# Expert rows kept as two fp16 halves and loaded by DMA transpose in the second layer

**Profiler page.** The page is one execution under the profiler, slowest core; times in us unless marked ns, Lnnn a source line. Parts: engine busy times, 40 slices in busy tenths (PEclk is TensorE's granted clock), DMA queues, the critical chain, the costliest instruction groups (busy, mean ns, idle before and its releaser), DMA issues. The chain is left out here.

```text
span 2786.7 us, 79268 instructions
## 1 busy us (share of the span) xinstructions
PE 2592.2 (93%) x21956; PEld 2246.2 (81%) x21957; DVE 1634.3 (59%) x5417; ACT 1138.8 (41%) x2732; POOL 758.5 (27%) x715
## 2 busy tenths in 40 slices
PE   7878748999999999999999949999999999999997
PEld 4555547888888888888888838888888888888886
DVE  6877565777787877777878723333333333333332
ACT  1545553545454544454555413333333333333332
POOL 0688751222222222222222201111111111111111
PEclk9888758999999999999999979999999999999999
DMA  7454662222222222222221351111111111111110
GB/s 294 167 174 146 235 195 74 77 75 79 78 79 74 76 73 76 76 79 78 78 73 61 138 202 49 46 50 45 49 47 45 49 49 45 51 45 49 46 45 18
DMA packets 97770, 243.12 MB, mean 87 GB/s; under 512 B 17469, under 2 KB 40009, under 8 KB 90960
## 3 DMA queue, kind: packets, MB, share of 16 engines
q1 hardware_dynamic: 66400, 163.59, 18.7%
q0 software_dynamic: 29040, 75.94, 7.6%
q10 hardware_dynamic: 2176, 2.11, 0.3%
HBM read 144.14 MB, written 101.24 MB: 88 GB/s over the span
## 5 line engine op out<-in xcount | busy, mean ns | idle before, releaser
L1416 PE MATMUL m_y_ps<-wall,m_h 128*128 x9888 | 1131.9, 275 | 7.1 <-ACT m_h L1482 3.4
L1392 PE MATMUL m_h_ps<-m_xT,wall 128*128 128x256 f16 x9888 | 1117.5, 273 | 6.7 <-issue 3.4
L1416 PEld LDWEIGHTS m_y_ps<-wall,m_h 128*128 128x128 f16 x9888 | 961.4, 98 | 141.7 <-issue 12.6
L1392 PEld LDWEIGHTS m_h_ps<-m_xT,wall 128*128 x9888 | 968.6, 98 | 123.3 <-issue 7.9
L1482 ACT ACTIVATE m_h<-m_h_ps 128x512 f16<-128x512 f32 x824 | 484.6, 598 | 869.2 <-PE m_h_ps L1392 866.6
L1589 DVE SCALAR_TENSOR_TENSOR m_h<-m_h_ps,m_h 128x512 f16<-128x512 f32 x824 | 550.7, 689 | 377.4 <-ACT m_h L1482 362.1
L1765 POOL DMA_INDIRECT rows<-m_xout,m_dest x206 | 233.8, 1135 | 848.0 <-DVE m_xout L1673 814.6
L1765 POOL DMA_INDIRECT out<-m_xout,m_dest x206 | 200.3, 973 | 964.9 <-ACT m_xout L1490 931.5
L526 POOL DMA_INDIRECT rows<-rowbuf,dest x192 | 244.7, 1274 | 138.4 <-ACT rowbuf L569 89.0
L1501 ACT ACTIVATE m_sq<-m_y_ps 128x256 f32<-128x256 f32 x206 | 77.0, 379 | 358.1 <-PE m_y_ps L1416 358.1
L1490 ACT ACTIVATE m_xout<-m_y_ps,m_sc 128x256 f32<-128x256 f32 x412 | 172.2, 471 | 115.6 <-DVE m_sc L1625 104.5
(11 more groups left out here) (221 smaller groups left out, 1737.9 us busy)
## 6 DMA issues: line engine op xcount, KB each, us to landing
m_xin<-rows SPq DMA_DIRECT2D x206, 258.0 KB, 2.6
wall<-in_x_fold SPq DMA_DIRECT2D x16, 1536.0 KB, 8.0
m_wf<-in_moe_w SPq DMA_DIRECT2D x32, 512.0 KB, 5.5
w_parts<-m_wparts SPq DMA_DIRECT2D x16, 1024.0 KB, 8.8
wall<-w_parts SPq DMA_DIRECT2D x16, 1024.0 KB, 14.6
wall<-in_moe_w SPq DMA_DIRECT2D x28, 512.0 KB, 7.1
w2t<-in_w_turned SPq DMA_DIRECT2D x16, 512.0 KB, 4.3
rows<-m_xout,m_dest POOLq DMA_INDIRECT x206, 3.0
```

What stands on the lines that cost most here:

```text
L1392: last = t.matmul(h_ps[:, f // 2, f % 2, :], w[:, wp, c, f * P:(f + 1) * P], xT[:, par, xp, c, :], start=(n == 0), stop=(n == 3 * KC - 1))
L1416: last = t.matmul(y_ps[:, r, 0:cols], h[:, par, hp, f, r * P:(r + 1) * P], w[:, wp, f, 0:cols], start=(n == 0), stop=(n == 3 * FC - 1))
```

**Timings so far.**

- median of 3 runs: 2789.58 us (2789.18 to 2792.86)
- profiled execution: 2788.53 us, span 2786.7 us
- granted TensorE clock, mean: 0.96
- TensorE matmul busy: 2592.2 us, 93%
- VectorE busy: 1634.3 us, 59%
- ScalarE busy: 1138.8 us, 41%
- GpSimd busy: 758.5 us, 27%

**Task.**

```python
def reference(**kwargs):
    ...
    attn_out = _attn_ref(**attn_kwargs)          # real part of the FFT over sequence and features
    x = attn_out.reshape(B * S, D)               # 24576 tokens of 256 features
    x = _moe_ref(x=x, **moe_kwargs)
    return _moe2_ref(x=x, **moe2_kwargs)

    # both expert layers, after routing each token to one of E=8 experts (F=1024):
    for e in range(E):
        mask = expert_idx == e
        ...
        h = np.maximum(x[mask] @ w1[e], 0.0)
        out[mask] = gate_w[mask, None] * (h @ w2[e])
```

**Patch.** The second row tensor gets a pitch of 264 words. The first layer writes each of its scaled rows into it as 256 fp16 high values and 256 fp16 low values (as many bytes as the fp32 row had), with the gate and the token number behind them; the low values are a new pass on VectorE, for which the next second product on TensorE and the scatter wait. The second layer loads the fp16 columns by a DMA with transpose straight into the operand of its first product, and the two words of the tail by a DMA of their own. Its transposes on TensorE and both passes that split the block are not issued. Left out below are two places that write rows of zeros, now with the pitch of the tensor.

```diff
--- before.py
+++ after.py
@@ -42,6 +42,7 @@
 NT = 2 * NC
 T1 = 2 * NT
 ROW = D + 2
+PITCH = (ROW, D + 8)
 BLK = 2 * P
 NB = TOK // BLK + E - 1
 NBT = NB + 3
@@ -172,7 +173,7 @@
             return nc.dram_tensor(name, shape, dt).ap()
 
 
-        rows = [dram(f"rows{l}", (ROWS, ROW), F32) for l in range(2)]
+        rows = [dram(f"rows{l}", (ROWS, PITCH[l]), F32) for l in range(2)]
         w1_parts = [dram(f"w1_parts{l}", (E, P, 2 * KC * F), F16) for l in range(2)]
         w2_parts = [dram(f"w2_parts{l}", (E, P, 2 * FC * (W2C, D)[l]), F16) for l in range(2)]
 
...
@@ -1254,10 +1255,14 @@
         wparts = sb("wparts", [P, 2, KC * F], F16)
         wmax = sb("wmax", [P, 6])
         wscale = k["wscale"]
-    xin = sb("xin", [P, 2, 2, ROW])
+    if first_layer:
+        xin = sb("xin", [P, 2, 2, ROW])
+    else:
+        tin = sb("tin", [P, 2, 2, 2])
     xT = sb("xT", [P, 2, 2, KC, BLK], F16)
     h = sb("h", [P, 2, 2, FC, BLK], F16)
-    xout = sb("xout", [P, 2, 2, ROW])
+    xout = sb("xout", [P, 2, 2, PITCH[1] if first_layer else D])
+    parts = xout[:].bitcast(F16)
     tailA = sb("tailA", [P, 2, 2, 2])
     tailB = sb("tailB", [P, 2, 2])
     sc = sb("sc", [P, 20, 2])
@@ -1265,15 +1270,16 @@
     rt = sb("rt", [P, 6, 2, E])
     cnt = sb("cnt", [P, E], BF16)
     dest = sb("dest", [P, 2, 2], I32)
-    t_ps = ps("t_ps", [P, KC, BLK])
+    if first_layer:
+        t_ps = ps("t_ps", [P, KC, BLK])
     h_ps = ps("h_ps", [P, 4, 2, BLK])
     y_ps = ps("y_ps", [P, 2, 512])
     r_ps = ps("r_ps", [P, 2 * E])
     w_tot = y_ps[:, 0, W2C:W2C + 1]
 
     sm = {n: sem(f"m{layer}_" + n) for n in (
-        "x_in0", "x_in1", "t_done", "x_hi", "x_lo", "h_done", "h_hi", "h_lo", "y_done",
-        "tail_in", "tail_out", "tail_end", "ep", "scale", "rows_out", "sumsq", "root", "fac", "exp", "cnt", "tri",
+        "x_in0", "x_in1", "t_in0", "t_in1", "t_done", "x_hi", "x_lo", "h_done", "h_hi", "h_lo", "y_done",
+        "tail_in", "tail_out", "tail_end", "ep", "scale", "rows_out", "rows_lo", "rows_end", "sumsq", "root", "fac", "exp", "cnt", "tri",
         "pos", "ready", "sc0", "sc1", "pool_passed",
         "w_in0", "w_in1", "w_sumsq", "w_all", "w_scale", "w_hi", "w_lo", "w_out", "dvW", "winv",
         "table", "table_ps", "pad_out")}
@@ -1315,10 +1321,16 @@
                 first_row = sp.value_load(at(blocks[0:1, 1, :], b), min_val=0, max_val=E * CAP)
 
                 if later(b, 2):
-                    sp.wait_ge(sm["t_done"], b - 1)
+                    sp.wait_ge(sm["t_done"] if first_layer else sm["h_done"], (b - 1) * (1 if first_layer else 4))
                     sp.wait_ge(sm["tail_in"], b - 1)
-                src = rows[layer][bass.ds(first_row, BLK)].rearrange("(p h) c -> p (h c)", h=2)
-                sp.dma_start(xin[:, par].rearrange("p h c -> p (h c)"), src).then_inc(sm[f"x_in{par}"], 16)
+                src = rows[layer][bass.ds(first_row, BLK)]
+                if first_layer:
+                    sp.dma_start(xin[:, par].rearrange("p h c -> p (h c)"),
+                                 src.rearrange("(p h) c -> p (h c)", h=2)).then_inc(sm[f"x_in{par}"], 16)
+                else:
+                    sp.dma_start(xT[:, par].rearrange("p q c n -> p (q c) n"), src.bitcast(F16)[:, 0:2 * D],
+                                 transpose=True).then_inc(sm[f"x_in{par}"], 16)
+                    sp.dma_start(tin[:, par], src[:, D:ROW].rearrange("(h p) c -> p h c", h=2)).then_inc(sm[f"t_in{par}"], 16)
 
             load(0, 0)
             load(1, 1)
@@ -1365,6 +1377,8 @@
 
             def turn(b, par, m):
 
+                if not first_layer:
+                    return
                 pe.wait_ge(sm[f"x_in{par}"], 16 * (m + 1))
                 if later(b, 1):
 
@@ -1375,11 +1389,14 @@
                         last = t.transpose(t_ps[:, c, r * P:(r + 1) * P], xin[:, par, r, c * P:(c + 1) * P], ident[:])
                 last.then_inc(sm["t_done"], 1)
 
-            def up(b, par):
+            def up(b, par, m):
 
                 e = pe.value_load(at(blocks[0:1, 0, :], b), min_val=0, max_val=E - 1)
-                pe.wait_ge(sm["x_hi"], b + 1)
-                pe.wait_ge(sm["x_lo"], b + 1)
+                if first_layer:
+                    pe.wait_ge(sm["x_hi"], b + 1)
+                    pe.wait_ge(sm["x_lo"], b + 1)
+                else:
+                    pe.wait_ge(sm[f"x_in{par}"], 16 * (m + 1))
                 w = wall[:, bass.ds(e, 1), 0:2 * KC * F].rearrange("p e (h k f) -> p (e h) k f", h=2, k=KC)
                 for f in range(FC):
                     if f % 2 == 0 and later(b, 1):
@@ -1403,6 +1420,8 @@
                 if later(b, 1):
 
                     pe.wait_ge(sm["rows_out"], 2 * b)
+                    if first_layer:
+                        pe.wait_ge(sm["rows_lo"], 2 * b)
                 if n is not None:
 
                     pe.wait_ge(sm["w_sumsq"], n + 1)
@@ -1430,7 +1449,7 @@
 
             def block(b, par, m, n=None):
 
-                up(b, par)
+                up(b, par, m - par)
                 counts(b - 2)
                 turn(b + 1, 1 - par, m)
                 down(b - 1, 1 - par, n)
@@ -1438,9 +1457,9 @@
             turn(0, 0, 0)
             if not first_layer:
                 pe.wait_ge(w_ready[layer], 16 * 2 * E)
-            up(0, 0)
+            up(0, 0, 0)
             turn(1, 1, 0)
-            up(1, 1)
+            up(1, 1, 0)
             turn(2, 0, 1)
             down(0, 0)
             if first_layer:
@@ -1455,7 +1474,7 @@
                 with pe.Fori(0, (NB - 3) // 2) as j:
                     for i in range(2):
                         block(2 * j + (2 + i), i, j + (1 + i))
-            up(NB - 1, 0)
+            up(NB - 1, 0, NB // 2)
             counts(NB - 3)
             down(NB - 2, 1)
             counts(NB - 2)
@@ -1487,8 +1508,8 @@
                 if later(b, 2):
                     act.wait_ge(sm[f"sc{par}"], 32 * m)
                 for r in range(2):
-                    s.activation(xout[:, par, r, 0:D], y_ps[:, r, 0:D], ACT.Identity,
-                                 scale=sc[:, 3, r:r + 1]).then_inc(sm["rows_out"], 1)
+                    dst = parts[:, par, r, 0:D] if first_layer else xout[:, par, r, :]
+                    s.activation(dst, y_ps[:, r, 0:D], ACT.Identity, scale=sc[:, 3, r:r + 1]).then_inc(sm["rows_out"], 1)
 
             def squares(b):
 
@@ -1568,19 +1589,22 @@
 
             def x_part(b, par):
 
+                if not first_layer:
+                    return
                 dve.wait_ge(sm["x_hi"], b + 1)
                 v.tensor_tensor(xT[:, par, 1], t_ps[:], xT[:, par, 0], ALU.subtract).then_inc(sm["x_lo"], 1)
 
             def tails(b, par, m):
 
-                dve.wait_ge(sm[f"x_in{par}"], 16 * (m + 1))
+                dve.wait_ge(sm[f"x_in{par}" if first_layer else f"t_in{par}"], 16 * (m + 1))
                 if later(b, 2):
 
                     if later(b, 3):
                         dve.wait_ge(sm[tails_read], b - 2)
                     v.tensor_copy(tailB[:], tailA[:, par]).then_inc(sm["tail_out"], 1)
                     dve.wait_ge(sm["tail_out"], b - 1)
-                v.tensor_copy(tailA[:, par], xin[:, par, :, D:ROW]).then_inc(sm["tail_in"], 1)
+                src = xin[:, par, :, D:ROW] if first_layer else tin[:, par]
+                v.tensor_copy(tailA[:, par], src).then_inc(sm["tail_in"], 1)
                 dve.wait_ge(sm["tail_in"], b + 1)
 
             def h_part(b, par, i):
@@ -1588,6 +1612,13 @@
                 dve.wait_ge(sm["h_hi"], 4 * b + i + 1)
                 v.scalar_tensor_tensor(h[:, par, 1, 2 * i:2 * i + 2, :], h_ps[:, i], 0.0, h[:, par, 0, 2 * i:2 * i + 2, :],
                                        ALU.max, ALU.subtract).then_inc(sm["h_lo"], 1)
+
+            def rows_low(b, par):
+
+                dve.wait_ge(sm["rows_out"], 2 * b + 2)
+                for r in range(2):
+                    v.scalar_tensor_tensor(parts[:, par, r, D:2 * D], y_ps[:, r, 0:D], sc[:, 3, r:r + 1], parts[:, par, r, 0:D],
+                                           ALU.mult, ALU.subtract).then_inc(sm["rows_lo"], 1)
 
             def epilogue_rows(b, par, m):
 
@@ -1683,6 +1714,8 @@
                 for i in range(4):
                     if up:
                         h_part(b, par, i)
+                    if i == 0 and ep and first_layer:
+                        rows_low(b - 2, par)
                     if i == 1 and ep and first_layer:
                         epilogue_b(b - 2)
                 if turn:
@@ -1711,6 +1744,8 @@
                     v.scalar_tensor_tensor(wparts[:, 1, half], wf[:, q, half], wmax[:, 3:4], wparts[:, 0, half],
                                            ALU.mult, ALU.subtract).then_inc(sm["w_lo"], 1)
 
+            if first_layer:
+                v.memset(xout[:, :, :, ROW:], 0.0).then_inc(sm["rows_end"], 1)
             x_part(0, 0)
             tails(0, 0, 0)
             step(0, 0, 0, ep=False)
@@ -1759,14 +1794,18 @@
```

(10 more changed lines are left out.)

**Predicted.** The prediction took TensorE to set the time where the change acts. From 2789.6 us it took 45 for transposes and 2 for evictions and added 12 for the VectorE passes: 2755 us, range 2738 to 2795.

**Effect.** Change in run time: +1.6%.

The changed kernel takes 2837.04 us (median of 4 runs, 2836.07 to 2838.45) beside 2790.64 us of the kernel before: a ratio of 1.0164 (95% interval 1.0149 to 1.018), 46 us slower. The profiled execution has a span of 2835.8 us.

A forecast was written before the change was run, and what follows sets the result against it.

The forecast's parts named there:

- removing the transposes in the second layer saves TensorE time on the critical path: Second layer, TensorE: four transposes of 0.44 us leave each of 103 blocks, 45 us less.
- The 2 us that were forecast for the first block's evictions: Second layer's first block: its evictions go too, entered in the sum as 2 us less.
- the transposing load hides: Second layer, DMA: a 256 KB load takes 3 to 8 us, wanted about 15.7 us after it may start.
- The main risk that was named: Second layer: at 15 us a block the transposing load makes DMA the bound, 420 us more, near 3200 us.
- the passes take about 0.7 us a block on VectorE: First layer, VectorE: two added 128x256 passes, half the size of a pair that took 1.29 us, take about 0.7 us.
- their price in the first layer is 10 to 15 us: First layer: TensorE loses some 0.3 us in a third to a half of about 100 blocks, 10 to 15 us.

**Why the prediction was wrong.**

The main cause of the slowdown is the pair of VectorE passes that write the low halves in the first layer. With those passes and the waits for them left out the kernel took 2746.0 us, 91 us less than the changed kernel (2837.0) and 44 us less than the kernel before (2790.5), and the first layer was back at its old length (1157.6 us; 1158.1 before, 1241.8 with the change).

- **That removing the transposes in the second layer saves TensorE time on the critical path:** right in mechanism. The layer went from 1143.3 to 1110.0 us. The size was off: 45 us were forecast for the transposes, 33 came. The missing 12 us were the turn of TensorE's two-block loop, which the transposes had covered: with that loop written out a block took the 10.48 us of its two products, and the layer 1097.6 us. The 2 us that were forecast for the first block's evictions lie between the layers. That stretch, from the last matmul of the first layer's first product to the first of the second layer's, became 3 us shorter (58.5 us before, 55.3 us after); no run tells how much of it the evictions were.
- **That the transposing load hides:** right. It landed in 3.2 us, at the low end of the 3 to 8 us that were assumed, where about three products, 15.7 us, stood open for it. The main risk that was named, a second layer bound by DMA at some 3200 us, did not come; the kernel was slower for another reason.
- **That the passes take about 0.7 us a block on VectorE:** nearly right, 0.87 us.
- **That their price in the first layer is 10 to 15 us:** this is the step that failed. The first layer became 84 us longer. The estimate read one step, with a margin of 0.3 us ahead of the second product, and charged a third to a half of the blocks with 0.3 us each. It put nothing on the loop that VectorE's steps run in, and nothing on VectorE's other results that TensorE waits for, the counts and the halves of h.
- **What was there in its place: the loop.** VectorE's loop body holds 12 blocks, and behind each jump back it stands still, 3.8 to 4.5 us in the kernel before. Of that, 1.8 to 2.6 us lie behind the last data that it waits for, ScalarE's sums of squares; in the changed kernel it is 4.2 to 4.7 us of 5.5 to 5.9. It had cost TensorE little: six blocks with a jump took 68.5 us, six without 67.7. With the passes added it falls on TensorE: the block behind a jump took 17.8 us in place of 12.4, and six blocks with a jump took 77.3 us. With VectorE's loop written out, so without the jump and the loop's register arithmetic but with the passes and all waits, the kernel took 2774.9 us and the first layer 1182.2. So 60 of the 84 us hang on the loop, 38 of them in the six blocks behind a jump (17.8 to 11.5 us each). It takes both, since with the loop and without the passes the layer took 1157.6 us. The change would then have been faster by 0.5% (0.3 to 0.6%) than the kernel before as it stood; what the kernel before would gain by the same rewriting was not measured.
- **Waiting or working?** Both. With the passes kept at their place but TensorE not waiting for them, the kernel took 2793.5 us and the first layer 1202.6, so that nearly half of its loss went; the rest came mostly as waits for the counts and for the halves of h, which now came later. With the same passes one instruction earlier on VectorE, ahead of the block's first low half, it took 2808.7 us, 28 us less for nothing but the order.
- **The clock added to it.** Behind one jump TensorE was idle for about half of 6 us, the granted clock of that stretch was 0.76, between the levels of 1.2 and 2.4 GHz, and the next 48 matmuls took 6.88 in place of 5.58 us. That was the least of it: over the six jumps they took 6.88 to 8.37 us, 12.7 us in all above 5.58, which is 15% of the first layer's loss. In the kernel before, and with VectorE's loop written out, they took 5.58 us at all six places.

The Trainium skill, "Runtime: NRT & Kernel Launch", section "Instruction fetch mechanics", says that a taken branch to a target outside the window held on chip must fetch it first and stalls the engine. The trace agrees as far as it goes: the idle time beyond the data sits behind the jump (4.29 us of 5.60) and is gone where the loop is written out. Three transfers of the kind instruction fall in those 5.60 us, and one in the 1.35 us at the same place of the written-out kernel; which engine they served the trace does not tell, so whether the idle time is a fetch stays open. It also stays open why it is 5.5 to 5.9 us in the changed kernel and 3.8 to 4.5 us in the kernel before and in the two runs without the passes or without the wait for them.

**What to carry to other kernels.**

Work that is moved off the engine that sets the end has to be charged to the engine that receives it, over its whole loop and not over one step: the worst step, here the one behind the loop's jump, shows whether there is room. An idle time that costs little now (some 4 us of VectorE in 12 blocks) is slack that is already spent. It pays to ask how much of an idle time data explains, and what idle time on the limiting engine does to its clock. And work taken from the limiting engine gives back less than its duration where it had covered something else, as the transposes covered the turn of TensorE's loop (12 of 45 us).

**What the runs showed of the hardware.**

- A DMA with transpose of 256 KB from HBM landed in 3.1 to 3.5 us (103 loads), where a plain load of 258 KB had taken 2.6 us. The Trainium skill, "Advanced Engine Details and Errata", section "X-Bar Transpose (TRN2)", calls such DMAs as fast as regular ones; by landing time the difference here was about 0.6 us.
- Behind a jump back over a body of 12 blocks VectorE stood idle 3.8 to 5.9 us, of which 1.8 to 4.7 us lay behind the last data that it waited for; written out, it resumed 0.1 us behind that data. The turn of TensorE's loop over two blocks, about 400 matmuls and weight loads, cost 0.25 us in the changed kernel (10.73 and 10.48 us a block in turn, 10.48 written out). Steps inside VectorE's loop were slower as well: TensorE took 71.0 us for six blocks, and 69.5 us with the loop written out.
- TensorE's clock fell to the lower level at each of the six jumps of the changed kernel (a granted clock of 0.76 over 6 us at one of them), in or behind two waits in one block, of 2.6 to 3.0 us for the counts and of 1.4 us ahead of the second product. In the kernel before, where the same two waits were at most 0.9 and 0.4 us, it stayed at the higher level there.
